# A gated recurrence with a channel mixer: the first stage of the kernel rebuilt

**Trace summary.** One profiled execution on the slowest core, in us unless ns is written; L12 is line 12 of the kernel. 1 busy time (PEld: TensorE's weight loads), 2 busy tenths in 40 slices (PEclk: granted clock), 3 DMA queues, 4 the chain that ended last, 5 costly groups with the idle time before them and its releaser, 6 DMA issues.

```text
span 400.2 us, 7734 instructions
## 1 busy us (share of the span) xinstructions
PE 373.5 (93%) x3148; PEld 338.5 (85%) x3148; DVE 184.1 (46%) x373; ACT 161.5 (40%) x374; POOL 100.5 (25%) x122
## 2 busy tenths in 40 slices
PE   7989587899799998999999998999999998999997
PEld 6777475699799996899999987899999977999996
DVE  6224687576542643363544435365335424432320
ACT  3362755555381573153454380154625111221310
POOL 4344573341422313041433013034141000000000
PEclk9999986999899999999999999999999999999999
DMA  6648966734137335233444444133310000001001
GB/s 184 174 133 283 311 183 210 275 108 125 52 113 231 108 96 167 65 131 115 125 137 139 146 133 152 54 106 88 113 52 2 0 18 34 2 0 34 16 8 43
DMA packets 23115, 44.68 MB, mean 112 GB/s; under 512 B 3000, under 2 KB 12840, under 8 KB 22952
## 3 DMA queue, kind: packets, MB, share of 16 engines
q1 hardware_dynamic: 23080, 44.19, 34.8%
HBM read 40.00 MB, written 4.09 MB: 110 GB/s over the span
## 4 chain that ended last, share of the span: by engine, by line
PE 85%; DVE 7%; ACT 4%; issue 3%; POOL 1%; POOLq 0%; DVEq 0%
PE ps_mlp L897 9%; PE ps_mlp L899 8%; PE ps_mlp L898 8%; PE ps_mlp L878 8%; PE ps_mlp L880 7%; PE ps_mlp L879 7%; PE ps_scores L762 7%; PE ps_y L778 6%; PE ps_mlp L884 3%; PE ps_mlp L883 3%; PE ps_mlp L843 3%; PE ps_y L793 3%; PE ps_mlp L737 3%; PE ps_y L802 2%; PE ps_mlp L864 2%
## 5 line engine op out<-in xcount | busy, mean ns | idle before, releaser
L897 PE MATMUL ps_mlp<-w_down_hi,h_hi 128*128 128x320 f32 x240 | 77.0, 321 | 2.6 <-DVE w_down_lo L1087 2.2
L898 PE MATMUL ps_mlp<-w_down_lo,h_hi 128*128 128x320 f32 x240 | 74.5, 310 | 0.0
L899 PE MATMUL ps_mlp<-w_down_hi,h_lo 128*128 128x320 f32 x240 | 74.4, 310 | 0.0
L1071 DVE SCALAR_TENSOR_TENSOR h_lo<-ps_mlp,h_hi 128x384 fp32r<-128x384 f32 x80 | 44.5, 556 | 64.2 <-ACT h_hi L662 64.2
L662 ACT ACTIVATE h_hi<-ps_mlp 128x384 fp32r<-128x384 f32 x80 | 39.1, 489 | 84.5 <-PE ps_mlp L884 84.5
L878 PE MATMUL ps_mlp<-ut_hi,w_up_hi 128*128 128x384 f32 x160 | 57.2, 357 | 1.0 <-DVE u_rows L1060 0.9
L880 PE MATMUL ps_mlp<-ut_hi,w_up_lo 128*128 128x384 f32 x160 | 53.8, 336 | 0.0
L879 PE MATMUL ps_mlp<-ut_lo,w_up_hi 128*128 128x384 f32 x160 | 53.8, 336 | 0.0
L897 PEld LDWEIGHTS ps_mlp<-w_down_hi,h_hi 128*128 128x128 f32 x240 | 45.6, 190 | 4.2 <-DVE w_down_lo L1087 2.5
L589 POOL TENSOR_TENSOR o_sb<-o_sb,den 128x320 f32<-128x320 f32 x24 | 17.4, 725 | 122.6 <-DVE den L1042 122.6
L898 PEld LDWEIGHTS ps_mlp<-w_down_lo,h_hi 128*128 128x128 f32 x240 | 45.7, 191 | 0.2
(11 more groups left out here) (83 smaller groups left out, 539.2 us busy)
## 6 DMA issues: line engine op xcount, KB each, us to landing
qk<-qk_heads SPq DMA_DIRECT2D x24, 448.0 KB, 4.5
g_max<-gate_rows SPq DMA_DIRECT2D x18, 512.0 KB, 3.7
kv<-kv_rows SPq DMA_DIRECT2D x24, 324.0 KB, 4.8
o_sb<-o_rows SPq DMA_DIRECT2D x8, 480.0 KB, 3.9
out<-out_sb SPq DMA_DIRECT2D x24, 160.0 KB, 1.8
faded<-state_decays SPq DMA_DIRECT2D x40, 80.0 KB
scratch<-w_up SPq DMA_DIRECT2D x6, 320.0 KB, 6.0
scratch<-w_down SPq DMA_DIRECT2D x1, 1600.0 KB, 6.5
```

What stands on the lines that cost most here:

```text
L897: pe.matmul(o, h_hi[:, m, ts], w_down_hi[:, m], start=(m == 0), stop=False)
L898: pe.matmul(o, h_hi[:, m, ts], w_down_lo[:, m], start=False, stop=False)
L899: last = pe.matmul(o, h_lo[:, m, ts], w_down_hi[:, m], start=False, stop=(m == NM - 1))
L1071: dve.scalar_tensor_tensor(out=h_lo[:, m], in0=bank(use, BT), scalar=0.0, in1=h_hi[:, m].bitcast(F32), op0=ALU.max, op1=ALU.subtract).then ...
```

**Starting point.**

| | before |
|---|---|
| time, median of 3 runs | 400.04 us (398.52 to 404.85) |
| the profiled execution | 401.91 us, span 400.2 us |
| TensorE busy, of the span | 93% |
| VectorE, ScalarE, GpSimd busy | 46%, 40%, 25% |
| mean granted TensorE clock | 0.983 |
| TensorE's share of the chain that ended last | 85% |

**Computes.**

```python
for t in range(S):
    m_new = np.maximum(f_gate[:, :, t] + m, i_gate[:, :, t])
    f_stab, i_stab = np.exp(f_gate[:, :, t] + m - m_new), np.exp(i_gate[:, :, t] - m_new)
    m = m_new
    C = f_stab * C + i_stab * outer(v_t, k_t)      # (B, H, D, D)
    n = f_stab * n + i_stab * k_t                  # (B, H, D)
    y[:, :, t] = sigmoid(o_gate[:, :, t]) * (C @ q_t) / np.maximum(np.abs(n @ q_t), 1.0)
u = x + mix_tokens(x, U, V)                        # x is y, heads side by side
out = u + np.maximum(u @ w_ch1, 0.0) @ w_ch2
```

**Modification.**

- The maxima are split into a high part (ScalarE) and a low part (VectorE), stacked on 64 partitions, and "rows" spreads them with single-pass float32r matmuls instead of float32 ones.
- The output gate uses sigmoid(x) = (1 + tanh(x/2))/2, with the half put into the denominator. `scale` now multiplies y rather than the gate, and `finish` adds 1 and multiplies.
- Nine of the 11 weight pieces are split within the first stage (before: six). The weights are loaded earlier, into buffers of their own.
- The first batch's `fade` (query times decay) moves from GpSimd to VectorE; so does the subtraction ahead of the second gate exponential.
- In a chunk the two halves of `weigh` stand around `finish`; `open` of the second batch and part of the exponentials move into `mixing`. The loose matmuls between the steps of `mixing` shrink from 5, 6, 6 and 3 to 3 and 4.
- At the start loose matmuls stand as 1, 5, 1 and, ahead of the second chunk's rows, 10 (before: 4, 1, 3 and 3).

```diff
 def rows(b, c):
-    for p, half in ROW_ORDER[c > 1]:
...
-                         ident[base:base + BH, one:one + 1].broadcast_to((BH, P)),
-                         source[half][:, c * P:(c + 1) * P], start=True, stop=True)
+    pe.wait_ge(run_max_lo, min(c, 2) + 1)
+    for half in range(2):
+        for p in range(PAIRS):
+            one = half * PAIRS + p
+            made = pe.matmul(ps_mlp[half][:, p * P:(p + 1) * P],
+                             pair_of_ones[:, one:one + 1].broadcast_to((2 * BH, P)),
+                             spread[:, c * P:(c + 1) * P], start=True, stop=True)
...
 def open_gates(b, half):
-    act.activation(o, o, ACT.Sigmoid).then_inc(o_opened, 1)
+    act.activation(o, o, ACT.Tanh, scale=0.5).then_inc(o_opened, 1)
...
+def spread_high(part, at):
+    act.activation(spread[0:BH, at], run_max[:, at], ACT.Copy).then_inc(run_max_hi, 1)
+def spread_low(n, at):
+    dve.tensor_tensor(spread[BH:2 * BH, at], run_max[:, at], spread[0:BH, at].bitcast(F32), ALU.subtract
+                      ).then_inc(run_max_lo, 1)
+def fade(b, c):
+    dve.tensor_tensor(faded[at, n % FRING], faded[at, n % FRING], qk[at, c % RING, 0], ALU.mult
+                      ).then_inc(q_faded_first, 1)
...
 def scale(b, c):
-    pool.tensor_tensor(o_sb[:, c], o_sb[:, c], den[:, :].unsqueeze(2).broadcast_to((P, H, D)),
+    pool.tensor_tensor(y, y, den[:, :].unsqueeze(2).broadcast_to((P, H, D)), ALU.mult
...
 def finish(b, c):
-    dve.tensor_tensor(x_sb[:, c].rearrange("p (h n) -> p h n", n=D), y_sb[:, :, 0:D], o_sb[:, c],
-                      ALU.mult).then_inc(x_made, 1)
+    dve.scalar_tensor_tensor(out=x_sb[:, c].rearrange("p (h n) -> p h n", n=D), in0=o_sb[:, c], scalar=1.0,
+                             in1=y_sb[:, :, 0:D], op0=ALU.add, op1=ALU.mult).then_inc(x_made, 1)
...
 # head_chunk(c), c > 0
+    steps += hi[0:1] if 2 * c - 1 < HIND_PIECES.start else []
     steps += [("scores", 0, c + 1)] if c < NC - 1 else []
     steps += [("unturn", 0, c - 1), ("combine", 0, c - 1)]
+    steps += [("weigh", 0, c + 1, 0)] if c < NC - 1 else []
+    steps += [("finish", 0, c - 1)]
+    steps += [("weigh", 0, c + 1, 1)] if c < NC - 1 else []
     steps += [("z", 0, c - 2, c - 1)] if c > 1 else []
-    steps += [("inter", 0, c), ("values", 0, c), ("lift", 0, c), ("finish", 0, c - 1)]
+    steps += [("inter", 0, c), ("values", 0, c), ("lift", 0, c)]
...
 # TensorE, before PLAN
-    fill(4, ps_y[:, 0, :])
-    fill(1, ps_y[:, 1, :])
+    fill(1, ps_y[:, 0, :])
+    fill(5, ps_y[:, 1, :])
     pe.wait_ge(ident_in_sb, 16)
     pe.wait_ge(gate_step, 4)
     turn_g(range(1))
-    pe.wait_ge(gate_step, 5)
+    fill(1, ps_y[:, 1, :])
     rows(0, 0)
     scores(0, 0)
-    fill(3, ps_y[:, 1, :])
     pe.wait_ge(gate_step, 7)
     pe.wait_ge(g_cols_made, 1)
     turn_g(range(1, NC))
-    fill(3, ps_y[:, 1, :])
-    pe.wait_ge(gate_step, 9)
+    fill(10, ps_y[:, 1, :])
     rows(0, 1)
```

More of the change, by code:

```diff
@@ L45 @@
 OGRP = NC // 2
+HIND_PIECES = range(WPIECES - 2, WPIECES)
 MBANKS = 3
-GROWS = P // 2 + BH
 HELD = range(1, TB)
-WARM = 512
+WARM = 4
 GAP = ("gap",)
@@ L68, in downs, with split @@
     return [(("down", b, blk, t, part), 3 * NM * DM // 2) for part in range(2)]
+def split(i):
+    return [("split_hi", 0, i), ("split_lo", 0, i)]
 def dense_units(b):
@@ L76, in dense_units @@
         if b == 0 and blk == 0:
-            for i in range(UP_PIECES, WPIECES):
-                units.insert(5 + 2 * (i - UP_PIECES), (("split_w", 0, i), 0))
+            for i in HIND_PIECES:
+                at = 4 + 2 * (i - HIND_PIECES.start)
+                units[at:at] = [(step, 0) for step in split(i)]
         for t in range(TB):
@@ L88, in dense_units, with first_mixing @@
     return units
+def first_mixing():
+    c = NC - 1
+    steps = [("scores", 1, 0), ("unturn", 0, c), ("combine", 0, c), ("z", 0, c - 1, c), ("fill", 0, 3)]
+    steps += [("weigh", 1, 0, 0), ("finish", 0, c), ("weigh", 1, 0, 1), ("z", 0, c, NC), ("fill", 0, 4)]
+    steps += [("wv", 1, 0), ("decay", 1, 1, 0)] + [("mix", 0, i) for i in range(TB)] + [("scores", 1, 1)]
+    steps += [("turn", 0, 0, 0), ("turn", 0, 0, 1), ("decay", 1, 1, 1), ("turn", 0, 0, 2), ("decay", 1, 1, 2)]
+    steps += [("fade", 1, 1), ("values", 1, 0), ("update", 1, 0), ("lift", 1, 0)]
+    steps += [("mix", 0, i) for i in range(TB, NC)]
+    return steps + [("grow", 1, 0), ("keep", 1, 1), ("wv", 1, 1), ("decay", 1, 1, 3), ("open", 1, 0)]
 def mixing(b):
-    held = [step for t in HELD for step, _ in downs(b - 1, NBLK - 1, t)] if b else []
     if b == 0:
-        held = [("fill", b, n) for n in (5, 6, 6, 3)]
+        return first_mixing()
+    held = [step for t in HELD for step, _ in downs(b - 1, NBLK - 1, t)]
     nxt = b + 1 < B
-    steps = [("z", b, 0, NC - 1)] if b else []
+    steps = [("z", b, 0, NC - 1)]
     if nxt:
@@ L143, in head_chunk @@
 def head_chunk(c):
+    if c == 0:
+        return [("values", 0, 0), ("lift", 0, 0), ("columns", 0), ("wv", 0, 0), ("scores", 0, 1), ("split_hi", 0, 0),
+                ("weigh", 0, 1, 0), ("weigh", 0, 1, 1), ("rows", 0, 2), ("update", 0, 0), ("grow", 0, 0),
+                ("open", 0, 0), ("split_lo", 0, 0), ("fade", 0, 1), ("keep", 0, 1), ("wv", 0, 1), ("copy_u", 0)]
     steps = []
     later = at_chunk(0, c + 1)
[L147 to L150, removed]
     for half in range(2):
@@ L153, in head_chunk @@
         steps += [("mask_probs", 0, c + 1, half)] if c < NC - 1 else []
+    hi, lo = zip(*[split(2 * c - 1 + i) for i in range(2)])
+    steps += hi[0:1] if 2 * c - 1 < HIND_PIECES.start else []
     steps += [("scores", 0, c + 1)] if c < NC - 1 else []
     steps += [("unturn", 0, c - 1), ("combine", 0, c - 1)]
+    steps += [("weigh", 0, c + 1, 0)] if c < NC - 1 else []
+    steps += [("finish", 0, c - 1)]
+    steps += [("weigh", 0, c + 1, 1)] if c < NC - 1 else []
     steps += [("z", 0, c - 2, c - 1)] if c > 1 else []
-    steps += [("inter", 0, c), ("values", 0, c), ("lift", 0, c), ("finish", 0, c - 1)]
+    steps += [("inter", 0, c), ("values", 0, c), ("lift", 0, c)]
+    steps += [("open", 0, 1)] if c == 2 else []
+    steps += [("split_v", 0)] if c == 3 else []
     if c < NC - 1:
-        steps += [("fade", 0, c + 1), ("weigh", 0, c + 1, 0), ("weigh", 0, c + 1, 1), ("update", 0, c), ("grow", 0, c)]
+        steps += [("update", 0, c), ("grow", 0, c), ("fade", 0, c + 1)]
+    steps += lo[0:1] if 2 * c - 1 < HIND_PIECES.start else []
     if c < NC - 2:
@@ L162, in head_chunk @@
     steps += [("rows", 0, c + 2)] if c + 2 < NC else []
[L163 to L168, removed]
+    steps += [hi[1], lo[1]] if 2 * c < HIND_PIECES.start else []
     return steps
@@ L196 @@
 HALVES = ((0, 1), (1, 0))
-ROW_ORDER = ([(p, half) for half in range(2) for p in range(PAIRS)],
-             [(p, half) for p in range(PAIRS) for half in range(2)])
 MLP = ("z", "mix", "turn", "up", "down")
@@ L251, in mlstm_channel_mix @@
         decays_sb = scratch[0:BH, 0:2 * (NC - 1) * P]
-        w_up_raw = scratch[:, 0:KD * FF].rearrange("p (k n) -> p k n", k=KD)
         w_down_raw = scratch[:, 0:NM * DM].rearrange("p (m n) -> p m n", n=DM)
-        table = sb("table", [P, 3])
+        table = sb("table", [P, 2])
         m_end = sb("m_end", [BH, NC])
@@ L286, in mlstm_channel_mix @@
         h_lo = sb("h_lo", [P, NM, BT], F32R)
-        warm = h_hi[:, :, :].rearrange("p m t -> p (m t)")[:, 0:WARM]
-        warm_raw = x_sb[:, :, :].rearrange("p c n -> p (c n)")[:, 0:WARM]
+        warm = h_hi[:, 0, 0:P]
+        warm_raw = x_sb[:, 0, 0:P]
+        spread = sb("spread", [2 * BH, S], F32R)
         out_sb = sb("out_sb", [P, 2, DM])
+        n = FF // 2
+        w_up_raw = [g_max[:, :, :, :].rearrange("p i h t -> p (i h t)")[:, i * n:(i + 1) * n] for i in range(4)]
+        w_up_raw += [out_sb[:, :, :].rearrange("p i n -> p (i n)"), x_sb[:, NC - 2:NC].rearrange("p c n -> p (c n)")]
         ps_scores = [ps(f"ps_scores{i}") for i in range(2)]
@@ L312, in mlstm_channel_mix @@
         w_up_in = [sem(f"w_up_in{i}") for i in range(UP_PIECES)]
-        w_down_in = sem("w_down_in")
+        w_down_in = [sem(f"w_down_in{i}") for i in range(NM // 2)]
         update_cleared = sem("update_cleared")
@@ L494, in _ @@
             sp.dma_start(u_sb[:, :, 0], u_mix).then_inc(u_in, 16)
-            sp.wait_ge(gate_step, 9)
-            sp.dma_start(run_max_copy, run_max).then_inc(rows_copied, 16)
+            for i in range(KD):
+                load_w_up(i)
             sp.wait_ge(decays_made, 1)
@@ L506, in _ @@
                 load_fade(0, c)
+            load_kv(0, 2)
+            load_o(0, 0)
+            for i in range(KD, UP_PIECES):
+                load_w_up(i)
+            sp.wait_ge(gate_step, 9)
             g_rows = run_max.rearrange("p (c t) -> p c t", t=P)
@@ L520, in _ @@
                     if (b, a[0]) == (0, 0):
+                        sp.dma_start(v_raw[:, :], v_mix).then_inc(v_in, 16)
                         sp.wait_ge(cols_turned, 4)
```

(47 more changed lines are left out.)

86 lines of the change are left out of this document (45 added, 41 removed).

**Estimate beforehand.** The first stage was taken as bound by waits through TensorE until about 24 us, then alternating ScalarE, VectorE and GpSimd; everything behind by TensorE. Terms of -17 + 5 = -12 us gave 388 us, range 381 to 395.

**After the run.** The edit saved 2.8% of the run time.

| | before | after |
|---|---|---|
| time, median of 4 runs | 399.7 us (398.52 to 404.85) | 387.85 us (386.86 to 389.32) |
| ratio, 95% interval | | 0.9716 [0.9671, 0.9761] |
| the profiled execution | 401.91 us, span 400.2 us | 387.7 us, span 386.0 us |
| first product of the mixer starts | 82.94 us | 71.12 us |
| first product with the second weight matrix starts | 103.69 us | 89.40 us |

The kernel became 11.9 us faster by these medians.

The account below looks back on a forecast made before the run.

Parts of the forecast that it names:

- The rows at the start: Second chunk's rows, first stage: one pass instead of several takes about 1 us instead of 3.78, giving about 4 us.
- The rows of the later chunks: Later chunks' rows: one pass takes about 0.5 us instead of 1.16, giving some 1.5 us more in the next two chunks.
- The table loads: Second and third opening of the gates: table loads of 1.28 us on the chain go, about 5 us.
- The order on VectorE: First stage: half a weighing fills VectorE's waits for the scaling, while VectorE takes five fades and three more splits.
- the filled gap: VectorE's 0.91 us wait for the scaling, once per chunk, is filled by half a weighing: about 4.5 us over five chunks.
- The 0.7 us for a fade: VectorE takes five fades, estimated at 0.7 us each from the finish's shape.
- The late split of the weights: Behind the first stage: the late split of a down piece, 1.17 us, and the wait around it give about 2 us.
- The cost: VectorE's five fades and three more splits of about 1.1 us come to 6.8 us, 5 of them on the chain.
- its way to slower: VectorE bounds every chunk, loose matmuls and early weight loads hold up the second chunk: near 409 us; over 2% slower, chance 0.04.

**Why the prediction was right, and which of its steps were not.**

**The outcome.** 388 us was forecast, with a range of 381 to 395, and 387.85 us was measured. The main cause is what was forecast: shorter work on the serial chain of the first stage. Three parts carry the larger share: single-pass rows in the first two chunks, tanh instead of sigmoid, and a new order on VectorE and GpSimd. Put back together, on a variant of the new kernel that loads and splits the second weight matrix late, they raised the time from 384.95 us (383.70 to 387.69) to 393.69 us (391.36 to 396.43), by 8.7 us, and the first stage by 6.0 us (these runs also lacked the ten loose matmuls). On the new kernel without the ten, they raised it from 387.31 to 394.17 us, by 6.9 us, and the stage by 5.9 us. That the forecast lies within 0.2 us of the result is luck: its terms were off in both directions, some 5.7 us of the gain come from parts that it didn't price, and 2.9 us were given back in a way that it didn't count. The prices of single parts that follow are good to about 2 us, since a dip of the clock late in the kernel, which comes and goes whatever was edited, adds 1.8 us to some executions.

**The rows at the start: 4 us forecast, 1.5 to 4 us shown.** With the rows of the first two chunks in float32 and no loose matmuls ahead of them the kernel took 391.28 us, against 387.31 us without those matmuls alone. At the same low clock level the second chunk's rows took 3.78 us in float32 and 1.97 us in one pass. The mechanism holds. But in the two traces the stage ends only 1.5 us later, and 1.8 us of the difference are the late dip.

**The rows of the later chunks: a saving that wasn't there.** The step "0.5 us" for a later chunk, and the 1.5 us drawn from it, failed: these rows took 1.16 us before and take 1.10 us after at the high level, 2.08 and 1.94 us at the low one. They were already almost twice as fast as those of the first two chunks, which the 3.78 and the 1.16 us hid, since they also differ in the clock level. The code before treated them differently: a later chunk's rows took turns between the maxima and a copy of them on other partitions; that this made them faster is likely, but no run shows it. Two rows should be set against each other only at the same level.

**The table loads: 5 us forecast, 3.7 us measured.** With Sigmoid and its loads back the kernel took 391.51 us. At the second opening VectorE then waits 1.75 us for a weight's high part behind two loads of 1.28 us. The mechanism holds; the loads were only partly on the chain.

**The order on VectorE: a net 2 us or less forecast, 2.7 us measured.** The prediction counted 4.5 us for the filled gap and set fades and splits against it. With the old order back the kernel took 390.52 us, and the stage ended 3.0 us later. The gap was not filled as forecast: the six waits for the scaling fell only from 5.4 to 3.3 us. The 0.7 us for a fade doesn't follow from the finish's row, which took 1.54 us, but came out right (0.68 to 0.95 us). What the prediction had missed is that the finish gets shorter: 0.49 us instead of 1.47 to 1.54 us in three chunks, because GpSimd's fade no longer runs beside it. The other way round, GpSimd's decay of the kept state went from 0.47 to 2.31 us beside VectorE's fade and splits. The Trainium skill, "SBUF — State Buffer", section "SBUF: two separate sides", says that a GpSimd instruction that reads SBUF and a VectorE instruction with two SBUF inputs exclude each other for the whole instruction; the trace agrees, since the finish that began 0.15 us behind a fade of 1.27 us ended 0.36 us after it.

**The late split of the weights: the wait was named rightly, the remedy cost more than it needed.** "The late split of a down piece [...] and the wait around it give about 2 us" was the step. The stretch from the first up to the first down product did shrink by 2.5 us. But with all down pieces split behind the stage, back to back, it stayed at 18.32 us, and the time was 386.49 us: it is enough that the last piece is split in time. With the second matrix loaded late and split one piece after each product, the last split ended at 88.6 us and the wait was back at 2.10 us, though the weights had landed long before.

**The cost: 5 us forecast on VectorE, 2.9 us given back, only in part there.** Loading and splitting the second matrix late made the new kernel 2.9 us faster, 384.95 us, and its first stage 3.0 us shorter (68.08 against 71.12 us). About 1.9 us of that lie in the load: it fills the transfer queue (98% busy from 25 to 60 us, 88.7% with the load late), the queries and keys land 8.8 instead of 5.2 us after their issue, and TensorE waits 2.81 us for them in the fifth chunk. About 1.1 us lie behind that wait and go with the splits on VectorE. The prediction named early loads that hold up operands only in its way to slower, and gave them no share of the sum. What the fades cost by themselves no run shows.

**The ten loose matmuls** left the time where it was within the spread: 387.31 us without them. They change the clock level of what follows (the rows 1.10 instead of 1.97 us), and in the traces the stage ends at 71.12 us with them and at 74.06 us without. Whether they are worth anything in the time stays open.

**What stays open.** With the three parts back and the second matrix late, 393.69 us, the kernel is still 5.7 us faster than the one before in the same group (399.36 us). This belongs to what was not tried by itself: the earlier load of the first matrix, the order of the first transfers and of the first matmuls, the new order between the two stages, and fewer loose matmuls. The traces say where to look. In that run the first chunk's values start at 16.15 us, 3.7 us earlier than before (19.85 us), although its rows are float32 again: before, the second chunk's scores (2.08 us) and six loose matmuls stood ahead of those values. And from the sixth chunk's values to the first up product, the stretch of `mixing`, it takes 13.6 us, against 18.2 us before.

**What to carry to other kernels.**

Before crediting a new instruction form with a saving, compare it with the old form at the same clock level and in the same place; here the rows of four of the six chunks had next to nothing to gain. When a serial stage is shortened, look at what its transfers do in that stretch: loading weights ahead cost about 1.9 us, because they shared a queue that was already full with operands that were due sooner, and the wait that it was to remove came from a late split and not from a late load. Two engines that slow each other (a finish of 0.49 against 1.5 us) are worth keeping apart in time, even when that moves work to the busier one. And where executions of one kernel differ by as much as the part that is tested, the end of the stage in the trace tells more than the time.

**What the runs showed of the hardware that was not expected.**

- The granted clock in the records can read 1.00 where TensorE runs at its lower level. In the kernel before, the stretch from 10 to 20 us reads 1.00, though the 16 scores there take 2.08 us, and 1.16 us at 44.13 us. In the trace without the ten matmuls the same 2.08 us stand under a granted clock of 0.50. The columns are as in the stretches above; all three lines are of the kernel before, the first from the stretches, the other two from TensorE in order of time.

```profile
10.00:20.00 10.00, 10.00 (x49) 7.77 (x49) 2.37 (x4) 3.89 (x11) 3.33 (x4) 1.00 0.62 174
```

```profile
17.84 2.08 PE L762 MATMUL ps_scores<-qk 40*128 40x128 f32 x16
...
44.13 1.16 PE L762 MATMUL ps_scores<-qk 40*128 40x128 f32 x16 [1.08 <-DVE probs L1011]
```

- The moment at which TensorE first reaches the higher level differs between executions with the same start: the first rows took 1.10 us in the trace of the kernel after and 1.97 us in the one with Sigmoid, with the same seven loose matmuls ahead of them.
- Late in the kernel TensorE's clock dips in some executions and not in others, under the same instructions: from 320 to 340 us the granted clock reads 0.91 in the kernel after and 1.00 without the ten loose matmuls, 300 us behind that edit. Of the eleven profiled executions five took 296.0 to 296.6 us from the first down product to the end, each with one stretch of 20 us at 0.91 (right behind the first down product in the kernel before, between 310 and 350 us in the others), and six took 294.6 to 294.8 us without such a stretch.
